# The first two feed-forward steps by column halves, with other loads, bank uses and a scale row in PSUM

## The edit

The first two feed-forward steps are both done by column halves: the left half needs only token tiles 0 and 1. They use two banks (4 and 1) and are issued before either is projected, with the turns of tiles 2 and 3 and the first beside-attention scores between the halves. The weight of step 2 gets a place of its own (`w1_third`). In the later steps the uses of the shared bank 6 are spread: the turned probabilities go between the two halves of `hidden`, the turned q and k behind the second half, the values between the halves of `project`; scores are issued at the end of a step for the next one. `g_row` is copied to PSUM bank 3 and read there by the first four `ln_centre`. The fifth block mean moves to the last `lead` step, with its copies on ScalarE. The keep-alive matmuls at the start go from 24 to 11, ScalarE copies q ahead of the exponents, and the queue issues `g_row` and the first four weights earlier.

```diff
     w1s = at("w1s", [P, 2, 2, KD, P], F32R, XT + 40960)
+    w1_third = at("w1_third", [P, 2, KD, P], F32R, 26112 + 2 * 6144)
     w2s = at("w2s", [P, 2, 4, D], F32R, XT + 49152)
...
     TURNED = LEAD + 4
-    LN_STEPS = {8: CT, 9: CT + 1, 12: CT + 2, 13: CT + 3}
+    LN_STEPS = {9: CT, 10: CT + 1, 12: CT + 2, 13: CT + 3}
     def beside(s):
...
     def turned_at(s):
-        return TURNED + 1 + s if TURNED + 1 + s < N_GROUPS else None
+        return TURNED - 1 + s if s >= 2 and TURNED - 1 + s < N_GROUPS else None
+    def valued_at(s):
+        return LEAD - 1 + s if LEAD - 1 + s < N_GROUPS else None
+    def w1_of(m):
+        return w1_third if m == 2 else w1s[:, m % 2]
     LAG_S, LAG_P, LAG_V = 3, 5, 6
-    SUMS_AT = {4: 0, 6: 1, 10: 2, 12: 3, 14: 4}
-    GATHER_AT = {5: 0, 7: 1, 11: 2, 13: 3, 15: 4}
+    SUMS_AT = {4: 0, 7: 1, 10: 2, 12: 3}
+    GATHER_AT = {5: 0, 8: 1, 11: 2, 13: 3}
+    SUMMED = len(SUMS_AT)
     def lead_turn(m):
-        return m if m < LEAD else m - 2 if LEAD + 2 <= m < TURNED + 2 else None
+        return m if m < LEAD else m - 3 if LEAD + 3 <= m < LEAD + LAG_V else None
     def done_before(steps, m):
...
     def mean_bank(m):
-        return banks[2 * (m % 2)]
+        return banks[2 * (m % 2)] if m < LEAD + LAG_V - 1 else banks[4]
     def nat_slot(i):
...
     def ln_bank(n):
-        return banks[n] if n < CT else banks[6]
+        return banks[n % 3] if n < CT else banks[6]
     def ln_buf(n):
...
     def h_bank(s):
-        return banks[4 + s % 2] if s >= FT else banks[4]
+        return banks[4 + s % 2] if s >= FT else banks[1] if s == 1 else banks[4]
+    def sum_order(s):
+        return (0, 2, 3, 1) if s == 0 else (0, 1, 2, 3)
     def score_banks(n):
...
             load_v(3)
+            sp.dma_start(g_row[:, :], g_ln.rearrange("(a n) -> a n", a=1).broadcast_to([P, D])).then_inc(g_in, 16)
+            load_w(0, 0)
             load_qk(4)
-            sp.dma_start(g_row[:, :], g_ln.rearrange("(a n) -> a n", a=1).broadcast_to([P, D])).then_inc(g_in, 16)
+            load_w(1, 1)
             load_v(4)
-            load_w(0, 0)
             load_qk(5)
-            load_w(1, 1)
+            load_w(2, 0)
             load_blocks(2)
+            load_w(3, 1)
             load_v(5)
...
             load_v(6)
-            load_w(2, 0)
-            load_w(3, 1)
             load_v(7)
...
             pool.wait_ge(w_lo, 2)
-            put_means(4)
-            pool.wait_ge(mean_put, 5)
+            put_means(SUMMED)
+            pool.wait_ge(mean_put, SUMMED + 1)
+            w_low(2, 2)
+            steps = block_means(2, 0, 0)
             ln_power(0)
-            steps = 0
-            for s in range(STEPS):
+            for s in range(1, STEPS):
                 c, i, r = s // FT, s // BODY, s % BODY
...
                     keep_p(m - LAG_P)
+                if m < LEAD:
+                    keep_q(m)
                 if LAG_S <= m < LEAD + LAG_S:
                     exponent(m - LAG_S)
-                if lead_turn(m) is not None:
-                    keep_q(lead_turn(m))
-                    if m >= LEAD:
-                        keep_k(lead_turn(m))
+                if m == LEAD + LAG_S - 1:
+                    act.wait_ge(g_in, 16)
+                    act.activation(banks[3][:, :], g_row[:, :], ACT.Copy).then_inc(g_kept, 1)
                 if m in (LEAD + LAG_S, LEAD + LAG_S + 1):
                     w_high(m - LEAD - LAG_S, m - LEAD - LAG_S)
-                if m == LEAD + LAG_V - 2:
+                if m >= LEAD and lead_turn(m) is not None:
+                    keep_q(lead_turn(m))
+                    keep_k(lead_turn(m))
+                if m == LEAD + LAG_V - 1:
                     xT_high(0, 0, 0)
                     xT_high(1, 1, 0)
-                if m == LEAD + LAG_V - 1:
-                    xT_high(2, 2, 0)
+                    act.wait_ge(mean_summed, SUMMED + 1)
+                    act.wait_ge(mean_gathered, SUMMED)
+                    act.activation(mean_sums[:, :], banks[4][:, 0:2 * DH], ACT.Copy).then_inc(sums_kept, 1)
+                    keep_q(TURNED - 1)
+                    keep_k(TURNED - 1)
+                    act.wait_ge(mean_gathered, SUMMED + 1)
+                    act.wait_ge(mean_put, SUMMED - 1)
+                    act.activation(mean_lead[WCOLS:WCOLS + NBLK, SUMMED % 2].rearrange("p h d -> p (h d)"),
+                                   banks[4][WCOLS:WCOLS + NBLK, 0:2 * DH], ACT.Copy).then_inc(mean_kept, 1)
             def w_high(m, r):
...
                 act.wait_ge(w_in[r % 2], 32 * (m // 2 + 1))
-                if past(m, 2):
+                if past(m, 3):
                     act.wait_ge(mm1_done, m - 1)
-                act.activation(w1s[:, r % 2, 0], w_raw[:, r % 2, 0].rearrange("p (k n) -> p k n", k=KD), ACT.Copy)
+                act.activation(w1_of(m)[:, 0], w_raw[:, r % 2, 0].rearrange("p (k n) -> p k n", k=KD), ACT.Copy)
                 if past(m, 4):
...
-            for s in range(FT):
-                n, m = beside(s), turned_at(s)
-                if s == 0:
-                    xT_high(3, 3, 0)
-                    keep_q(TURNED)
-                if n is not None:
-                    exponent(n)
-                relu_high(s)
-                w_high(s + 2, (s + 2) % 4)
-                if n is not None:
-                    keep_p(n)
-                if m is not None:
-                    keep_q(m)
+            xT_high(2, 2, 0)
+            xT_high(3, 3, 0)
+            w_high(2, 2)
+            keep_q(TURNED)
+            keep_k(TURNED)
+            relu_high(0)
+            exponent(LEAD)
+            for s in range(1, FT):
+                if s == 1:
+                    relu_high(s)
+                if valued_at(s) is not None:
+                    keep_p(valued_at(s))
+                if s >= 2:
+                    relu_high(s)
+                if turned_at(s) is not None:
+                    keep_q(turned_at(s))
                 if s in LN_STEPS:
                     xT_high(LN_STEPS[s], LN_STEPS[s] - CT, 1)
+                w_high(s + 2, (s + 2) % 4)
+                if beside(s) is not None:
+                    exponent(beside(s))
                 if s == FT - 2:
...
-                    pe.wait_ge(p_kept, LEAD + m - TURNED)
+                    pe.wait_ge(p_kept, LEAD + m - TURNED + 1)
                 to_q, to_k = turn_banks(m)
...
                     pe.wait_ge(attn_out, LEAD)
+                    pe.wait_ge(q_kept, TURNED)
                     pe.wait_ge(k_kept, TURNED)
...
                     pe.wait_ge(attn_out, n)
-                if n >= LEAD and turned_at(n - LEAD) is not None:
-                    pe.wait_ge(k_kept, TURNED + n - LEAD + 2)
-                if n >= LEAD and n - LEAD in LN_STEPS:
-                    pe.wait_ge(xT_lo, LN_STEPS[n - LEAD] + 1)
+                if n >= LEAD and turned_at(n - LEAD + 1) is not None:
+                    pe.wait_ge(k_kept, turned_at(n - LEAD + 1) + 1)
+                if n >= LEAD and n - LEAD + 1 in LN_STEPS:
+                    pe.wait_ge(xT_lo, LN_STEPS[n - LEAD + 1] + 1)
                 if g == 0:
...
                     gather_means(GATHER_AT[m], m)
-                if LAG_V <= m:
+                if LAG_V <= m < LEAD + LAG_V - 1:
                     values(m - LAG_V)
...
                 if m == LEAD + LAG_V - 2:
-                    pe.wait_ge(lowest, GROUP * LEAD)
-                    pe.wait_ge(mean_kept, len(GATHER_AT))
-                    keep_clock(banks[3], 4)
+                    keep_clock(banks[2], 4)
+                if m == LEAD + LAG_V - 1:
+                    keep_clock(banks[2], 4)
                     ln_turn(0)
                     ln_turn(1)
-                if m == LEAD + LAG_V - 1:
-                    keep_clock(banks[3], 4)
-                    ln_turn(2)
-                    keep_clock(banks[3], 4)
+                    sum_blocks(SUMMED, m)
+                    values(m - LAG_V)
+                    turn_qk(TURNED - 1)
+                    gather_means(SUMMED, m)
+                    keep_clock(banks[2], 4)
             def ln_turn(n):
...
                     pe.wait_ge(lowest, GROUP * LEAD)
+                    if n == CT - 1:
+                        pe.wait_ge(xT_lo, 1)
                 else:
...
                     if s == 0:
-                        pe.wait_ge(p_kept, LEAD)
-                        pe.wait_ge(mean_kept, len(GATHER_AT))
-                    elif s <= FT:
+                        pe.wait_ge(mean_kept, SUMMED + 1)
+                    elif 2 <= s <= FT:
                         pe.wait_ge(h_lo, s)
-                    else:
+                    elif s > FT:
                         pe.wait_ge(h_lo, s - 1)
...
                         pe.wait_ge(xT_lo, CT * (c + 1))
-                if s == 0:
+                w1 = w1_of(s)
+                if s <= 1:
...
                     for k in range(KD):
```

(130 more changed lines are left out.)

## The program it belongs to

```python
def attention(q, k, v):                      # (2, 8, 768, 64), block 32, window 16
    k_sum = k.reshape(B, H, nb, 32, D).max(axis=3)
    v_sum = v.reshape(B, H, nb, 32, D).mean(axis=3)
    scores_l = where(|i - j| < 16, scale * q @ k.T, -1e9)
    scores_s = scale * q @ k_sum.T + log(32)
    a = softmax(concat([scores_l, scores_s]))          # sum + 1e-9
    return a @ concat([v, v_sum])

def feed_forward(x, g_ln, w_ch1, w_ch2):     # x (2, 768, 512), w_ch1 (512, 2048)
    xn = (x - mu) / sqrt(var + 1e-6) * g_ln
    return x + maximum(xn @ w_ch1, 0.0) @ w_ch2

def mix(x, w_theta, w_tok_r, w_tok_i, w_ch):
    theta = x @ w_theta
    u = x + w_tok_r @ (x * cos(theta)) + w_tok_i @ (x * sin(theta))
    return u + maximum(u @ w_ch, 0.0)

out = mix(feed_forward(attention(q, k, v)))
```

## The kernel as it stood

| what | before |
|---|---|
| median of three runs | 549.88 us |
| profiled execution | 549.57 us, span 547.8 us |
| TensorE matmul busy | 532.1 us (97%) |
| VectorE busy | 217.4 us (40%) |
| ScalarE busy | 200.7 us (37%) |
| GpSimd busy | 211.9 us (39%) |
| TensorE in the chain that ended last | 87% of the span |
| mean granted TensorE clock | 0.994 |

### Profiler output for the unedited kernel

The page is one execution under the profiler, slowest core; times in us unless marked ns, Lnnn a source line. Parts: engine busy times, 40 slices in busy tenths (PEclk is TensorE's granted clock), DMA queues, the critical chain, the costliest instruction groups (busy, mean ns, idle before and its releaser), DMA issues.

```text
span 547.8 us, 9359 instructions
## 1 busy us (share of the span) xinstructions
PE 532.1 (97%) x3668; PEld 439.7 (80%) x3668; DVE 217.4 (40%) x576; ACT 200.7 (37%) x410; POOL 211.9 (39%) x186
## 2 busy tenths in 40 slices
PE   8889699999999999999999999999999999999998
PEld 8677578887878788888887888888888888888886
DVE  2778733434443334333333313223445443712212
ACT  1667335445534326344434424251333231500000
POOL 3112472634235738393856566451511102000000
PEclk9999979999999999999999999999999999999999
DMA  9979973321233232222334222312444416734511
GB/s 180 169 169 230 207 168 100 99 77 42 78 106 126 79 114 77 78 77 78 113 126 142 83 77 78 115 39 77 173 172 174 167 50 246 268 134 155 198 71 38
DMA packets 84083, 67.76 MB, mean 124 GB/s; under 512 B 47880, under 2 KB 72712, under 8 KB 82312
## 3 DMA queue, kind: packets, MB, share of 16 engines
q1 hardware_dynamic: 83240, 64.55, 40.1%
q0 software_dynamic: 800, 2.62, 1.2%
HBM read 54.13 MB, written 12.58 MB: 122 GB/s over the span
## 4 chain that ended last, share of the span: by engine, by line
PE 87%; SPq 8%; DVE 2%; DMA 1%; issue 1%; ACT 1%; ACTq 0%
PE bank L736 77%; PE bank L742 4%; SPq L292 3%; PE bank L808 2%; PE bank L849 2%; SPq L304 1%; SPq L303 1%; DVE x L1300 1%; PE bank L825 1%; DMA w_raw<-in_moe_w_ch 1%; SPq L306 1%; SPq L305 1%; DMA vwin<-in_v 1%; PE bank L760 1%; PE bank L762 0%
## 5 line engine op out<-in xcount | busy, mean ns | idle before, releaser
L736 PE MATMUL bank<-xT,w1s 128*128 128x512 f32 (+1 forms) x588 | 145.5, 393 | 1.0 <-DVE xT L1237 1.0
L736 PE MATMUL bank<-w2s,hs 128*128 128x512 f32 x576 | 142.7, 393 | 0.5 <-DVE hs L1306 0.5
L736 PEld LDWEIGHTS bank<-xT,w1s 128*128 128x128 f32 x588 | 107.6, 189 | 22.8 <-DVE xT L1237 1.2
L736 PEld LDWEIGHTS bank<-w2s,hs 128*128 128x128 f32 x576 | 106.6, 188 | 22.6 <-DVE hs L1306 1.0
L481 POOL TENSOR_TENSOR w1s<-w_raw,w1s 128x512 fp32r<-128x512 f32 x48 | 62.4, 1299 | 145.5 <-ACT w2s L607 145.3
L736 PE MATMUL bank<-zs,tokT 128*128 128x512 f32 x432 | 103.5, 393 | 0.3 <-DVE x L1300 0.3
L736 PEld LDWEIGHTS bank<-zs,tokT 128*128 128x128 f32 x432 | 80.1, 188 | 16.7 <-issue 0.5
L1306 DVE SCALAR_TENSOR_TENSOR hs<-bank,hs 128x512 fp32r<-128x512 f32 x48 | 33.1, 691 | 102.3 <-ACT hs L642 102.3
L642 ACT ACTIVATE hs<-bank 128x512 fp32r<-128x512 f32 x48 | 28.7, 598 | 116.0 <-PE bank L736 115.9
L483 POOL TENSOR_TENSOR w2s<-w_raw,w2s 128x512 fp32r<-128x512 f32 x48 | 65.0, 1354 | 0.0
L571 ACT ACTIVATE prob<-low,row_low 128x120 f32<-128x120 f32 x96 | 30.1, 384 | 51.4 <-DVE row_low L1163 51.3
(11 more groups left out here) (106 smaller groups left out, 541.9 us busy)
## 6 DMA issues: line engine op xcount, KB each, us to landing
w_raw<-in_moe_w_ch SPq DMA_DIRECT2D x96, 256.0 KB, 2.9
tok_split<-tokT SPq DMA_DIRECT2D x6, 1536.0 KB, 5.5
tokT<-tok_split SPq DMA_DIRECT2D x6, 1536.0 KB, 6.4
qk_nat<-in_k SPq DMA_DIRECT2D x16, 192.0 KB, 3.6
qk_nat<-in_q SPq DMA_DIRECT2D x16, 192.0 KB, 4.3
vwin<-in_v SPq DMA_DIRECT2D x16, 176.0 KB
out<-y_out POOLq DMA_DIRECT2D x10, 256.0 KB, 3.0
tok_raw<-in_moe_w_tok_r SPq DMA_DIRECT2D x6, 384.0 KB, 3.0
```

The costliest lines, as they stand in the source:

```text
L736: mm = pe.matmul(dst, lhs(a), rhs(b), start=first and i == 0, stop=last and i == 2)
```

## On the chip

The edit hardly moved the run time (-0.46%).

| what | before | after |
|---|---|---|
| median of 20 runs each | 550.08 us | 548.05 us |
| lowest and highest | 548.3, 554.74 us | 545.48, 549.92 us |
| ratio, 95% interval | | 0.9954 (0.9941 to 0.9968) |
| profiled execution, span | 549.57, 547.8 us | 548.13, 546.4 us |
| TensorE busy | 532.1 us | 530.7 us |

The change made the kernel 2.0 us (0.46%) faster. The two profiled executions differ by 1.4 us of span. The forecast was a gain of 8 us.

What follows compares the result with a forecast made beforehand. Ahead of 70 us a chain through VectorE and ScalarE was taken to bound the kernel, TensorE after it. Gaps 4, half clock 2.5, centring 1.5, keep-alive 1, less block mean 1, gave 8 us: 542 us, range 538.5 to 547.5.

Steps and rivals of the forecast that it cites:

- the gaps: TensorE's idle times between 58 and 70 us, 5.2 us together; about 4 us of them forecast as won.
- the lead: Work ahead of the first feed-forward steps: centring some 1.5 us won, fewer keep-alive matmuls 1 us, fifth block mean 1 us lost.
- 2.5 us of half clock: Stretch to about 75 us where TensorE ran at half clock; 2.5 us estimated as won once idle time there is gone.
- the steps beside attention stay full of TensorE work: Later steps beside attention: no new TensorE idle time, waits of the shared bank covered; no loss put into the sum.
- strongest way to the other side: Queue stops at step 2's weight, later loads some 4 us later, ScalarE holds exponents back, half clock: 552 us; slower 0.06.
- The scale row in PSUM: Centring reads its row from PSUM, 0.69 instead of 1.40 us; two or three on the path give some 1.5 us.
- The moved fifth block mean: It now lies in the tight stretch, with two copies on ScalarE: 1 us lost.
- The start with fewer keep-alive matmuls: At the start, 13 fewer free 4 us, of which loads of q and k let perhaps 1 us through.

## Afterwards

### Why the prediction was wrong

**The outcome.** A gain of 8 us was forecast, to 542 us, and 2.0 us were measured (548.05 us). The main cause of the small gain is that the weights of feed-forward steps 4 and 5 landed late, and that ScalarE, waiting for them in order, held back the exponents for which TensorE then waited (1.58 and 2.19 us in the profile). With only these two loads issued earlier the kernel took 542.25 us, against 548.05 us of the changed kernel and 550.15 us of the kernel before: 7.9 us of gain. That this is nearly the 8 us forecast is in part luck: the gaps gave 1.7 us more than was put down for them, and the lead, which gave less, and the longer steps, which were not in the sum, took it back. With 24 matmuls at the start in both that do no work but keep TensorE busy (keep-alive matmuls, 11 in the changed kernel), which keeps the start alike, the early weights alone gave 3.9 us (548.09 to 544.16 us). The other 1.9 us of the 5.8 were not taken apart. A part of them goes with the clock: four of the changed kernel's 20 executions had a mean granted clock of 1.000, and four of the six with early weights; among these the medians are 546.6 and 542.1 us, 4.5 us apart. Whether the late weights themselves bring the clock down in some executions is not shown.

**The gaps at 58 to 70 us.** The prediction counted 4 of 5.2 us of idle time and 2.5 us of half clock as won. That was right, and a little low. In the changed kernel there is no idle time of TensorE between 58 and 78 us and no matmul at half clock. Step 2 begins at 70.44 us instead of 80.13 us. About 1.2 us of these 9.7 are no gain: by the order of the code one turn of probabilities and two of q and k that stood ahead of this point now come later (0.35 to 0.5 us each), so 8.5 us were won, 0.3 us of them ahead of 58 us: 8.2 us against the 6.5 us of these two terms.

**The step that failed.** The prediction added up what it won ahead of 70 us and charged nothing behind: it let "the steps beside attention stay full of TensorE work". They did not: TensorE waited 1.58 and 2.19 us there for the exponents. It had named the mechanism as its strongest way to the other side: the queue stops at the weight of step 2 until that of step 0 is split, the later loads follow behind, and the weight of step 4 comes late. It priced that way at 552 us, as something that happens whole or not at all, and left it out of the likeliest case. It happened in part: SyncE issued the weight of step 2 at 52.05 us after 2.7 us without an issue, right after GpSimd had split that of step 0 (until 51.97 us), and that of step 4 at 75.99 us, 4.5 us later than before. What the prediction did not count is that the kernel's own lead moves the need forward: ScalarE was free for the weights of steps 4 and 5 at 74.9 and 84.8 us, where it took them at 85.2 and 93.1 us before, so the need came 10.3 and 8.4 us earlier. Before, they had landed some 10 and 6.5 us ahead of their use; now they landed 4.6 and 5.2 us after ScalarE was free for them. The half clock that the prediction feared with it did not come in the profiled execution: after gaps of 1.58 and 2.19 us the next large matmuls took 1.62 and 1.63 us for six.

**That it was the order on ScalarE.** The change itself put the exponents there: before, they stood ahead of the weight in each step, and now they stand behind it. With the exponents put ahead of the weight on ScalarE again and the loads left late, the kernel took 544.88 us, 3.2 us less than the changed one. With the load order of before it took 547.81 us: it stalled 3.0 us at 50 us, for the weight of step 1, with 1.7 us more at the lower clock behind it, instead of 3.8 us at 80 to 92 us. With either order of loads the cost came through what stood behind the late weight on ScalarE.

**The longer steps, not in the sum.** A step beside attention without waits takes 8.1 us in the changed kernel (8.09 from 107.27 to 115.36 us) and 7.9 us before (7.90 from 103.89 to 111.79 us). The prediction took moving the small matmuls as free. Nearly all of the 0.2 us is in one place: the last two transposes of q and k take 0.31 us up to the scores behind them, and took 0.14 us up to large matmuls. The large matmuls take 5.9 us a step in both. TensorE in order of time, first of the changed kernel:

```profile
110.67 0.38 PE L796 MATMUL bank<-ident,qk_nat 128*128 128x128 f32 x2
110.98 0.76 PE L845 MATMUL bank<-kT,qT 64*64 64x96 f32 x32
111.67 1.66 PE L770 MATMUL bank<-w2s,hs 128*128 128x512 f32 x6
113.25 0.69 PE L887 MATMUL bank<-vwin,probT 120*64 120x65 f32 x16
113.87 1.65 PE L770 MATMUL bank<-w2s,hs 128*128 128x512 f32 x6
```

and of the kernel before:

```profile
103.75 0.38 PE L762 MATMUL bank<-ident,qk_nat 128*128 128x128 f32 x2
103.89 1.64 PE L736 MATMUL bank<-xT,w1s 128*128 128x512 f32 x6
105.46 0.76 PE L808 MATMUL bank<-kT,qT 64*64 64x96 f32 x32
106.15 0.69 PE L849 MATMUL bank<-vwin,probT 120*64 120x65 f32 x16
106.77 1.65 PE L736 MATMUL bank<-xT,w1s 128*128 128x512 f32 x6
```

Before, scores and values are one block, entered from large matmuls (1.57 us up to them); after, they are two, the values entered from large matmuls (1.58 us), the scores from the transposes, and this second entry is the 0.17 us. With them side by side again in eight of the steps, a step took 7.93 us in the trace; that the whole kernel gains by it is not shown (542.24 against 542.25 us). From step 2 to step 16 the lead fell by 8.0 us: 3.8 us are the two waits, about 1.2 us the small work put off, and the remaining 3 us are steps that are longer by 0.2 to 0.4 us and one wait of 0.27 us at 161 us. That last part is a remainder and was not taken apart by a run of its own.

**The lead.** The scale row in PSUM was sized at 1.5 us. The instruction did become faster, 0.74 us in all four against 0.75, 1.19, 1.40 and 1.43 us, but the trace shows no path that it shortened: TensorE turns each of the four tiles 1.7 us or more after its centring has ended, and from 52 us it runs without a gap to step 0, on turns, the block mean and keep-alive matmuls, having waited 0.33 and 0.55 us for ScalarE's copies of k. Step 0 begins only 0.28 us earlier in the profile. TensorE's waits of 0.72 and 0.23 us for the centring before are gone, but whether by the faster instruction or by the later turns no run separates. The moved fifth block mean, charged with 1 us, shows no wait of its own. The start with fewer keep-alive matmuls was sized at 1 us. The first turn of q moved from 9.36 to 6.45 us, and 2.43 us of it went into a wait for the first v at 14.86 us, with the half clock behind it: the fourth scores begin at 20.41 us, against 20.51 us before. Of medians it measured 0.0 us in the changed kernel and 1.9 us with the early weights, and some 1.5 us in those executions of the changed kernel whose mean clock was 1.000.

### What to carry to other kernels

When an engine that sets the pace is moved ahead by several microseconds, ask of every load in the next steps when it is issued and what stands behind it on the engine that converts it; a load can be in time for its own consumer and still be late for what waits behind it in order. Price a way that can go wrong by its parts, and put the likely part into the sum. Before spreading small matmuls among large ones, count the switches between shapes per step, since each can have a price that returns in every step (here 0.17 us for one from 128-row transposes to 64-row scores).

### What the runs showed of the hardware

**VectorE beside GpSimd.** The centring with both large inputs in SBUF took 0.75 us at 51.5 us, with GpSimd idle, 1.19 and 1.43 us while GpSimd split weights, and 1.40 us while it copied block means; two of GpSimd's splits beside it took 1.72 instead of 1.27 us. With one input in PSUM the first two, from 49.56 us on, took 0.74 us each with GpSimd splitting weights from 49.45 us on, and GpSimd's took 1.28 and 1.27 us. GpSimd before:

```profile
52.25 1.27 POOL L481 TENSOR_TENSOR w1s<-w_raw,w1s 128x512 fp32r<-128x512 f32 x1 [5.82 <-ACT w2s L607]
53.48 1.72 POOL L483 TENSOR_TENSOR w2s<-w_raw,w2s 128x512 fp32r<-128x512 f32 x1
```

The Trainium skill ("SBUF — State Buffer", section "Who interferes with whom") says that a VectorE instruction with two SBUF inputs contends with a GpSimd instruction that reads SBUF, and one with a single SBUF input, outside the two-port modes, does not. The traces agree, by the numbers above.

**The clock after a short gap.** In the changed kernel a wait of 2.43 us at 12.4 us, after small matmuls, was followed by scores of 1.28 us (at 16.74 us) instead of 0.76 us, the lower of the two clock levels (1.2 against 2.4 GHz). Waits of 1.58 and 2.19 us in the full steps were followed by none. In another execution with the same start a wait of 1.63 us left the clock up (mean 1.00 from 12 to 20 us), and with the exponents first one of 1.57 us did not (0.79). And with the load order of before the gap of 3.02 us at 50 us was followed by eight keep-alive matmuls that took 1.89 us together, against 1.06 us for eight ahead of it. The length of the gap alone does not say which comes.
